# Moving the q, k and v loads of an attention stage from ScalarE's DMA queue to SyncE's

**Profile.** How to read it: one execution, slowest core, us unless ns; L and a number is a source line. 1 busy time by engine, 2 the same in 40 slices (tenths; PEclk the granted TensorE clock), 3 DMA queues, 4 the chain that set the end, 5 groups by cost and what they waited for, 6 DMA issues and landing times. The chain is left out here.

```text
span 1091.8 us, 14175 instructions
## 1 busy us (share of the span) xinstructions
PE 1038.1 (95%) x4740; PEld 828.4 (76%) x4740; DVE 745.0 (68%) x956; ACT 545.5 (50%) x936; POOL 625.8 (57%) x562
## 2 busy tenths in 40 slices
PE   7999997899999999999999997899999999999998
PEld 3444443345899988899899986799989899899987
DVE  4788855888665569677337777565668778527874
ACT  6888875497343344454334452432435444434541
POOL 5666666806464745565755655446745656555662
PEclk9999998899999999999999998899999999999999
DMA  8999999730333333333543374533333333453345
GB/s 260 305 315 302 338 306 310 253 111 16 101 104 107 109 94 95 108 104 93 183 143 109 109 225 155 156 109 108 109 101 101 96 109 106 124 176 109 109 148 185
DMA packets 134808, 169.26 MB, mean 155 GB/s; under 512 B 34896, under 2 KB 131664, under 8 KB 134736
## 3 DMA queue, kind: packets, MB, share of 16 engines
q1 hardware_dynamic: 109008, 151.83, 44.8%
q10 hardware_dynamic: 25728, 16.52, 5.4%
HBM read 130.94 MB, written 37.36 MB: 154 GB/s over the span
## 5 line engine op out<-in xcount | busy, mean ns | idle before, releaser
L422 POOL TENSOR_TENSOR w_lo<-whole,w_hi 128x384 fp32r<-128x384 f32 x420 | 474.7, 1157 | 347.6 <-ACT w_hi L562 347.4
L499 PE MATMUL acc<-a_hi,w_hi 128*128 128x448 f32 x882 | 326.0, 370 | 11.1 <-DVE a_lo L740 10.8
L499 PE MATMUL acc<-a_hi,w_lo 128*128 128x448 f32 x882 | 323.8, 367 | 0.0
L499 PE MATMUL acc<-a_lo,w_hi 128*128 128x448 f32 x882 | 323.8, 367 | 0.0
L562 ACT ACTIVATE w_hi<-whole 128x384 fp32r<-128x384 f32 x420 | 198.8, 514 | 61.7 <-DMA whole<-s_store 36.3
L499 PEld LDWEIGHTS acc<-a_hi,w_hi 128*128 128x128 f32 x882 | 166.4, 189 | 30.2 <-DVE a_lo L740 12.8
L451 PE MATMUL acc<-prob,v_one 112*128 112x448 f32 x384 | 175.3, 581 | 8.6 <-issue 8.5
L499 PEld LDWEIGHTS acc<-a_lo,w_hi 128*128 128x128 f32 x882 | 166.5, 189 | 14.1 <-issue 0.2
L499 PEld LDWEIGHTS acc<-a_hi,w_lo 128*128 128x128 f32 x882 | 166.3, 189 | 14.2
L499 PE MATMUL acc<-b_hi,w_hi 128*128 128x448 f32 x378 | 143.7, 380 | 17.8 <-DVE b_lo L740 10.1
L578 ACT ACTIVATE b_hi<-blk 128x448 fp32r<-128x448 f32 x126 | 69.1, 575 | 148.3 <-DVE blk L765 70.0
(11 more groups left out here) (61 smaller groups left out, 1022.7 us busy)
## 6 DMA issues: line engine op xcount, KB each, us to landing
whole<-s_store SPq DMA_DIRECT2D x240, 192.0 KB, 2.3
whole<-w_in SPq DMA_DIRECT2D x180, 192.0 KB, 2.3
raw_w<-w_in SPq DMA_DIRECT2D x120, 192.0 KB, 3.9
s_store<-sum_w SPq DMA_DIRECT2D x120, 192.0 KB, 4.5
qk_raw<-qk_in ACTq DMA_DIRECT2D x24, 448.0 KB, 5.5
v_one<-v_in ACTq DMA_DIRECT2D x48, 112.0 KB, 4.7
part_store<-sig SPq DMA_DIRECT2D x24, 224.0 KB, 2.8
sig<-part_store SPq DMA_DIRECT2D x24, 224.0 KB, 4.1
```

Source lines behind the costliest of these rows:

```text
L422: nc.gpsimd.tensor_tensor(w_lo[:, n % RING, :], whole[:, n % RING, :], w_hi[:, n % RING, :].bitcast(F32), ALU.subtract).then_inc(w_lo_done, 1)
L499: last = nc.tensor.matmul(bank(q, BANK_OF[i]), w[:, n % RING, cols], m[:, i, c, :], start=(i < 4 and c == 0 and t == 0), stop=(c == KCH - ...
```

**Timings so far.**

- median of 3 runs: 1093.6 us
- the profiled execution: 1093.6 us, span 1091.8 us
- TensorE busy: 1038.1 us (95%)
- VectorE busy: 745.0 us (68%)
- GpSimd busy: 625.8 us (57%)
- ScalarE busy: 545.5 us (50%)
- DMA queue q1 (SyncE): 151.83 MB, 44.8% of 16 engines
- DMA queue q10 (ScalarE): 16.52 MB, 5.4% of 16 engines

**Computes.**

```
q, k, v: (4, 12, 448, 64)                    # batch, heads, positions, head size
scores = cap * tanh((q @ k^T / sqrt(64)) / cap)
attn   = exp(scores - max) / sum
x      = (attn @ v), heads joined            # (1792, 768)
h      = max(x @ w1, x @ w2, x @ w3)         # 768 -> 768
x      = h @ w_out
g      = x @ w_gate ; val = x @ w_val        # 768 -> 1536
out    = (silu(g) * val) @ w_out2            # (1792, 768), float32
```

**Patch.**

`load_qk` and `load_v` move as they are from ScalarE's program to SyncE's. The first two pairs are loaded ahead of the first raw weight blocks. In iteration g of SyncE's loop q and k of pair g + 2 are issued first, then come the raw loads and stores of two quads and the store of a normalised block, and v of pair g + 2 is issued last. The semaphores that the loads wait for are the same; SyncE waits for them in order with its other work.

```diff
--- before.py
+++ after.py
@@ -284,6 +284,20 @@
 
         @block.sync
         def _(sp):
+            def load_qk(g):
+                if g >= 2:
+                    sp.wait_ge(qk_split, g - 1)
+                sp.dma_start(qk_raw[:, g % 2, :, :], qk_in[g, :, :, :]).then_inc(qk_loaded[g % 2], 16)
+
+            def load_v(g):
+                if g < 2:
+                    sp.wait_ge(ones_done, 4)
+                else:
+                    sp.wait_ge(value_done, CH * (g - 1))
+                for h in range(2):
+                    sp.dma_start(v_one[:, g % 2, h, :, v_cols[h]],
+                                 v_in[g, :, h, :, :]).then_inc(v_loaded[g % 2], 16)
+
             def load_raw(i):
                 if i >= 2:
                     sp.wait_ge(sum_done, 4 * (i - 1))
@@ -358,9 +372,14 @@
                     sp.dma_start(blk[:, SLOT_OF[i], :], x_store[c, i, :, :]).then_inc(x_loaded[i], 16)
 
             sp.dma_start(cap[:, :], cap_in).then_inc(cap_loaded, 16)
+            for g in range(2):
+                load_qk(g)
+                load_v(g)
             for i in range(2):
                 load_raw(i)
             for g in range(ALL_PAIRS):
+                if g + 2 < ALL_PAIRS:
+                    load_qk(g + 2)
                 for i in range(SUMS_PER_PAIR * g, SUMS_PER_PAIR * (g + 1)):
                     if i + 2 < QUADS:
                         load_raw(i + 2)
@@ -373,6 +392,8 @@
                         sp.wait_ge(sum_stored[i], 64 * QUADS // 2)
                     for n in range(RING):
                         load_weights(n)
+                if g + 2 < ALL_PAIRS:
+                    load_v(g + 2)
             for i in range(4):
                 sp.wait_ge(x_stored[i], 16 * KCH)
             for q in range(ALL_QUADS):
@@ -533,20 +554,6 @@
 
         @block.scalar
         def _(act):
-            def load_qk(g):
-                if g >= 2:
-                    act.wait_ge(qk_split, g - 1)
-                act.dma_start(qk_raw[:, g % 2, :, :], qk_in[g, :, :, :]).then_inc(qk_loaded[g % 2], 16)
-
-            def load_v(g):
-                if g < 2:
-                    act.wait_ge(ones_done, 4)
-                else:
-                    act.wait_ge(value_done, CH * (g - 1))
-                for h in range(2):
-                    act.dma_start(v_one[:, g % 2, h, :, v_cols[h]],
-                                 v_in[g, :, h, :, :]).then_inc(v_loaded[g % 2], 16)
-
             def weigh(a):
                 act.wait_ge(score_done, a + 1)
                 if a >= NP:
@@ -615,19 +622,11 @@
                               (c21_done, q + 1))[n])
                 nc.scalar.activation(tmp[:, n % 2, :], source, ACT.Tanh, scale=0.5).then_inc(gate_tanh, 1)
 
-            for g in range(2):
-                load_qk(g)
-                load_v(g)
             act.wait_ge(cap_loaded, 16)
             nc.scalar.activation(table_warm[:, :], cap[:, :], ACT.Tanh)
             act.wait_ge(scale_done, 2)
             for a in range(STEPS):
                 weigh(a)
-                g = a // CH
-                if a % CH == 0 and 2 <= g + 2 < ALL_PAIRS:
-                    load_qk(g + 2)
-                if a % CH == 2 and 2 <= g + 1 < ALL_PAIRS:
-                    load_v(g + 1)
                 n = 2 * (a // CH - RING_FROM - 1) + a % CH - 1
                 if a % CH in (1, 2) and 0 <= n < FIRST_HI:
                     weights_hi(n)
```

**After the run.** The edit cost 1.0% of the run time.

The changed kernel takes 1103.69 us (median of 4 runs, 1100.26 to 1107.71) against 1093.59 us (4 runs, 1089.18 to 1094.57): a ratio of 1.0102, 95% interval 1.0057 to 1.0146, so 10.1 us slower. The profiled execution took 1107.68 us, span 1105.9 us.

A forecast was written before the change was run, and what follows sets the result against it. Attention was taken to become bound by SyncE's transfer-limited iterations, 12.6 us a pair against TensorE's 10 us. Adding 15 us for attention and 3 us for the clock to 1093.6 us gave 1111.6 us; predicted 1111 us, between 1099 and 1128.

The forecast's parts named there:

- What bounds attention: Attention: SyncE's queue, with the weight sums, takes 12.6 us a pair against 10 us for TensorE, which nothing held before.
- The start of pair 16, put at 206 us: Attention: pair 16 waits for quad 29; sums end near 204 us, 7 us sooner, so it starts near 206 us.
- 3 us for the clock: Attention: TensorE is gappy for 150 us, and gaps lowered the granted clock before, so 3 us are added.
- Eight pairs of 10 us, to 286 us: End of attention: from pair 16 on, eight pairs of 10 us end at 286 us against 271 us before, +15 us.
- Nothing behind attention moves: Stages after attention: no change in time expected.
- ScalarE's issue time is worth nothing: ScalarE in attention: 0.91 us of issue a pair for v and 0.35 us for q and k were off the path.
- The way to the other side: one queue serves the sums better: Attention: x_store waits vanish, half of 14 us idle comes back, 1087 us; chance of faster 0.07.
- Which load it is: SyncE's queue: v of pair g+2 is issued after the sums of iteration g, so pair 16 waits for quad 29.
- The sums' own pace: SyncE's queue in attention: 12.6 us a pair because of transfer, with the DMA share at 0.95 and 320 GB/s.

**Why the prediction was right in direction and too high by 7 us.**

**What bounds attention, and why the change is slower.** The prediction said that SyncE's iterations with two quads of sums are slower than TensorE's pairs (12.6 against 10 us), and that loads put among them hold TensorE to their pace. That was right, and it is the main cause of the 10.1 us. (The 12.6 us were read from one iteration; the mean before was 13.6 us.) After the change the iterations take 12.4 us, TensorE waits 21.2 us for v where it waited for none, and attention ends at 281.2 us against 269.8 us. It is the place in the queue that makes v late: the buffer of one v had been free for 10.4 us and that of a later one for 9.0 us when SyncE came to issue them. With one quad of sums in an iteration instead of two, in both kernels, each pair took 10.0 us, TensorE was full, and attention ended at 247.3 us with the loads on SyncE's queue and 249.4 us with them on ScalarE's: the loss in attention had vanished with the sums' pace. That runs against the view that the loads cost more in one queue by themselves, and so do the landing times: v took 3.4 us from issue to landing in the one queue, against 4.8 us in its own.

**The start of pair 16, put at 206 us.** The prediction let the sums end near 204 us, 7 us sooner than before, and pair 16 (counted from 0) wait for them. SyncE's last store of sums starts at 195.1 us against 210.6 us before, so the sums ended 9 us sooner than forecast. The prediction took 315 GB/s; from 30 to 180 us the changed kernel moved 329 GB/s, where the kernel before moved 313. Pair 16 starts its values at 204.6 us all the same, but not for the reason given: its v was issued at 195.6 us and had landed by 198.6 us. What held it was pair 15, whose v was issued at 186.7 us, one iteration earlier, and used at 191.9 us after 2.95 us of waiting, and whose four rounds then took 12.7 us. That 204.6 us lies so near to 206 us is in part luck.

**3 us for the clock.** The prediction added 3 us for a lower granted clock. It did fall, to 0.89 to 0.94 from 60 to 210 us. Where another wait for v follows, the slow stretch costs little: SyncE waited only 1.1 us for TensorE from 30 to 180 us, so v came no later for it, and behind the slow stretches that began at 117.8 and 142.2 us the next wait for v was 0.17 and 0.22 us, where the long ones were 2.5 to 3.4 us. Behind the last wait, at 191.9 us, nothing takes it up: the clock was 0.50 (1.2 GHz) from 192 to 197 us, after a wait of 2.95 us, and that is what makes the four rounds of pair 15 take 12.7 us instead of 10.0 us. So 2.7 us were lost to the clock there, close to the 3 us. The kernel before has such a loss too: behind its last long wait its two rounds from 204.8 us on took 7.4 us instead of 5.0 us, at a clock of 0.65.

**Eight pairs of 10 us, to 286 us.** From the first values of pair 16 to the first product TensorE needs 76.6 us, not 80, since the last two rounds have no scores to form beside their values. These are the two terms that were mis-sized: pair 16 with the clock's 3 us added, 209 us against 204.6 us measured, 4.4 us too much, and the pairs behind it, 3.4 us too much. The end before was estimated at 271 us where it is 269.8 us, which takes 1.2 us of the error back. So the prediction had +18 us for attention and +11.4 us were measured.

**Nothing behind attention moves.** In the profiled executions the stage behind attention is 2.7 us longer (824.7 against 822.0 us). By the medians the whole loss is 10.1 us, below the 11.4 us of attention alone, and the four executions of the kernel before differ by 5.4 us among themselves. Whether that stage changed is not shown.

**ScalarE's issue time is worth nothing.** Right. With one quad of sums in an iteration, where nothing else held TensorE, attention was 2.1 us shorter with the loads off ScalarE's queue, but all of that lies at the start, and not in a wait of TensorE: the first round of values starts at 10.9 us in both and takes 1.85 us against 3.35 us, so that the second begins at 13.5 us against 15.6 us. From there on both run 2.49 us a round. In the changed kernel itself the second round begins at 14.6 us.

**The way to the other side: one queue serves the sums better.** Its premise came true. The iterations sped up from 13.6 to 12.4 us, VectorE's 23.1 us of waits for x_store went, and the last sum started 15.5 us sooner. What failed is the conclusion: the sums are off TensorE's path as long as q, k and v don't hang on them. The kernel before let TensorE run ahead of the sums, with 61.6 us of attention left when the last sum began, and paid for the sums only late, when x_store came late; the changed kernel has 88.5 us left at that point, since it paid in every pair.

**Which load it is.** The prediction put it all on v. That is a true limit, but not the only one: with v alone back on ScalarE's queue the kernel took 1103.9 us (1.0080), with TensorE waiting 20.7 us for the split q and k from 30 to 200 us instead. With q and k alone back it took 1110.3 us (1.0148). Moving v ahead of the sums within the queue brought nothing back, 1113.2 us (1.0158, an interval that overlaps the changed kernel's 1.0102), and attention ended at 290.2 us: its wait for the values of an earlier pair (13.2 us from 30 to 180 us, against 1.1 us) then stopped the sums and the next q and k.

**The sums' own pace.** The prediction called it transfer. That is a part: with half of the raw columns left out the iterations fell from 12.4 to 11.2 us and the time to 1085.6 us, not to the 1071 to 1080 us that transfer alone would have given. The rest was not taken apart; SyncE's issues are a candidate, as four raw loads and four stores cost it 1.8 and 2.2 us of issue a quad.

The Trainium skill, Trainium Kernel Development and Optimization (Key Constraints), says that DMAs of several issuing engines run on the same 16 DMA engines and that issuing from several "only saves the sequencer's issue time". These runs show one more thing that a second issuing engine gives: a load there doesn't stand behind the waits of the first one's program. The Trainium skill, DMA: Bandwidth & Descriptors (Anatomy of one DMA), states, in a section on DMAs issued by GpSimd, that a semaphore wait is made by the issuing sequencer before the DMA is dispatched. The kernel with v moved ahead of the sums agrees with it for SyncE: it spent 13.2 us waiting for values, and the sums' transfers behind them were not issued meanwhile.

**What to carry to other kernels.**

Before a load is moved to another issuing engine, compare the time of one iteration of that engine's program with the pace of the engine that the load feeds: if it is longer, the whole stage can come to run at it, as here, whether the load stood first in the iteration (q and k) or last (v). Look at each load of the stage by its own need; here either of two alone was enough to tie the stage. A wait moved ahead in an in-order queue stops everything behind it, so an earlier place in the program need not make a load earlier, and can make the rest later. When the effect of a lower clock is estimated, look at the stretch behind the last wait: there it is not taken up by another wait.

**What the runs showed of the hardware that was not expected.**

- All q, k and v loads in the one queue landed sooner than in their own: v in 3.4 us against 4.8 us, q and k in 4.8 against 5.6 us, x_store in 4.2 against 5.5 us (medians, 30 to 180 us, one profile each), and the core moved 329 GB/s against 313 GB/s in that stretch. With half of the sums left out, at a lower DMA share, v again landed sooner in the one queue, in 2.3 us against 3.2 us.
- With v alone in SyncE's queue it landed in 4.9 us, and with all three in 3.4 us.
- Executions of one kernel differ by over 1%, and the slower ones mostly show a lower mean granted clock: sixteen executions of the kernel before went from 1088.3 us at a mean clock of 0.985 to 1100.8 us at 0.980; six of the seven above 1098 us were at 0.975 to 0.978.
